# Routing of the last token groups on VectorE, and the first bucket's zeros written ahead of attention

**Profile.** How to read it: one execution, slowest core, us unless ns; L and a number is a source line. 1 busy time by engine, 2 the same in 40 slices (tenths; PEclk the granted TensorE clock), 3 DMA queues, 4 the chain that set the end, 5 groups by cost and what they waited for, 6 DMA issues and landing times.

```text
span 1472.6 us, 24919 instructions
## 1 busy us (share of the span) xinstructions
PE 1378.0 (94%) x9386; PEld 1229.0 (83%) x9387; DVE 602.4 (41%) x1065; ACT 465.0 (32%) x804; POOL 169.4 (12%) x300
## 2 busy tenths in 40 slices
PE   7985539999999999999999999999999999999996
PEld 6884539999999999998888888888888888888885
DVE  5653524634452553435343333424333343333422
ACT  3654513533342443333132222312222232222311
POOL 1442420000000000003610010101001010010101
PEclk9987669999999999999999999999999999999998
DMA  7776443643562552533020010100001010010000
GB/s 254 263 257 204 163 167 123 221 150 128 199 206 99 180 212 76 195 104 104 1 57 1 1 57 0 57 0 21 36 0 57 0 57 0 0 57 0 28 0 28
DMA packets 46179, 138.55 MB, mean 94 GB/s; under 512 B 6641, under 2 KB 6641, under 8 KB 46129
## 3 DMA queue, kind: packets, MB, share of 16 engines
q1 hardware_dynamic: 22944, 70.44, 14.2%
q0 software_dynamic: 15792, 52.74, 10.1%
q10 hardware_dynamic: 7392, 14.68, 2.9%
HBM read 94.57 MB, written 43.01 MB: 93 GB/s over the span
## 4 chain that ended last, share of the span: by engine, by line
PE 92%; issue 2%; DMA 2%; POOL 2%; DVE 1%; ACT 0%; POOLq 0%; SPq 0%; DVEq 0%
PE psum L940 28%; PE psum L942 27%; PE psum L941 27%; PE psum L876 2%; PE psum L950 2%; PE psum L928 2%; PE psum L887 1%; PE psum L894 1%; DMA stage<-in_w_stream 1%; PE psum L901 1%; POOL rows_dram L351 0%; DMA x_in<-rows_dram 0%; DMA rows_dram<-zeros 0%; ACT wa_hi L449 0%; POOL out L437 0%
## 5 line engine op out<-in xcount | busy, mean ns | idle before, releaser
L604 ACT ACTIVATE elu<-psum 128x512 f32<-128x512 f32 x144 | 86.1, 598 | 551.5 <-PE psum L942 551.5
L823 DVE TENSOR_SCALAR elu<-elu 128x512 f32<-128x512 f32 x144 | 61.9, 430 | 467.7 <-ACT elu L604 463.7
L940 PE MATMUL psum<-wa_hi,h_hi 128*128 128x512 f32 x576 | 225.3, 391 | 0.0
L942 PE MATMUL psum<-wa_hi,h_lo 128*128 128x512 f32 x576 | 224.3, 389 | 0.0
L941 PE MATMUL psum<-wa_lo,h_hi 128*128 128x512 f32 x576 | 224.2, 389 | 0.0
L942 PE MATMUL psum<-xs_hi,wb_lo 128*128 128x512 f32 x576 | 224.2, 389 | 0.0
L941 PE MATMUL psum<-xs_lo,wb_hi 128*128 128x512 f32 x576 | 224.2, 389 | 0.0
L940 PE MATMUL psum<-xs_hi,wb_hi 128*128 128x512 f32 x576 | 224.1, 389 | 0.0
L940 PE MATMUL psum<-xs_hi,wa_hi 128*128 128x400 f32 (+1 forms) x448 | 144.5, 322 | 6.4 <-issue 6.0
L940 PE MATMUL psum<-h_hi,wa_hi 128*128 128x400 f32 (+1 forms) x448 | 145.1, 324 | 0.0
L759 DVE SCALAR_TENSOR_TENSOR h_lo<-psum,h_hi 128x512 fp32r<-128x512 f32 x112 | 77.2, 690 | 164.1 <-ACT h_hi L525 164.1
(11 more groups left out here) (141 smaller groups left out, 1872.8 us busy)
## 6 DMA issues: line engine op xcount, KB each, us to landing
stage<-in_w_stream SPq DMA_DIRECT2D x80, 512.0 KB, 3.6
qk<-in_qk_t SPq DMA_DIRECT2D x36, 512.0 KB, 5.3
x_in<-rows_dram POOLq DMA_DIRECT2D x14, 1024.0 KB, 6.2
y_dram<-y_out ACTq DMA_DIRECT2D x14, 1024.0 KB, 6.4
v_in<-in_v SPq DMA_DIRECT2D x36, 260.0 KB, 3.9
rows_dram<-zeros POOLq DMA_DIRECT2D x9, 1024.0 KB, 7.6
x_in<-y_dram POOLq DMA_DIRECT2D x8, 1024.0 KB, 5.6
elu<-y_dram POOLq DMA_DIRECT2D x1, 1024.0 KB, 5.5
```

The lines of the kernel that those rows point to most:

```text
L604: act.activation(elu_e[f % 2], mid[f % 4][:, :], ACT.Exp).then_inc(e_made, 1)
L823: dve.tensor_scalar(elu_e[f % 2], elu_e[f % 2], 1.0, -1.0, ALU.min, ALU.add).then_inc(t_made, 1)
L940: pe.matmul(dst, a[0], b[0], start=first, stop=False)
L942: return pe.matmul(dst, a[1], b[0], start=False, stop=last)
```

**Timings so far.**

| what | value |
|---|---|
| median of 3 runs | 1477.19 us |
| lowest and highest | 1476.12 and 1482.43 us |
| time of the profiled execution | 1474.09 us |
| its span in the profile | 1472.6 us |
| TensorE busy | 1378.0 us (94%) |
| VectorE busy | 602.4 us (41%) |
| ScalarE busy | 465.0 us (32%) |
| GpSimd busy | 169.4 us (12%) |
| mean granted TensorE clock | 0.967 |

**Task.**

```python
def _attn_ref(q, k, v):                       # q, k, v: (8, 8, 576, 64)
    ...                                       # chunks of 64 positions attend within themselves
    scores = scale * np.matmul(q_c, k_c.transpose(0, 1, 2, 4, 3))
    scores = scores - np.max(scores, axis=-1, keepdims=True)
    attn = np.exp(scores)
    attn = attn / (np.sum(attn, axis=-1, keepdims=True) + 1e-09)
    out = np.matmul(attn, v_c)

def _moe_ref(x, w_gate, w_output_gate, w1, w2):   # x: (4608, 512), 8 experts, hidden 1024
    logits = x @ w_gate
    e_idx = np.argmax(logits, axis=1)
    ...                                           # probs: softmax of the logits
    gate_w = probs[np.arange(N), e_idx]
    eom = 1.0 / (1.0 + np.exp(-(x @ w_output_gate)))
    for e in range(E):
        mask = e_idx == e
        ...
        h = np.maximum(x[mask] @ w1[e], 0.0)
        ye = h @ w2[e]
        out[mask] = gate_w[mask, None] * eom[mask, e, None] * ye

def _moe2_ref(x, w_in, w_out):                    # hidden 2048
    h = x @ w_in
    g = np.where(h > 0.0, h, alpha * (np.exp(np.minimum(h, 0.0)) - 1.0))
    return (g @ w_out).astype(np.float32)
```

**Patch.** Three things change. `choose` and `place` of the last three groups (8 tiles) are issued on VectorE, in the middle of its iterations, with one reduction in place of the three folding additions; GpSimd keeps their scatters, each of which now waits for its group's row numbers. The first 512 rows of the first bucket are filled with zeros before the attention loop, and GpSimd waits for that fill. The fill behind the rows of the first bucket is issued after the load of its first block; how many fills each load waits for is read from a new table, `fills_before`, 16 for the first load and 32 + 16e for the others of expert e.

```diff
+    ON_POOL = len(GROUPS) - 3
...
+            chain.then(pool.iota(fills_before[:, :, :], pattern=[[16, E], [0, MOST]], base=32, channel_multiplier=0))
+            chain.then(pool.memset(fills_before[:, 0, 0:1], 16))
...
             def scatter(n):
                 pool.wait_ge(x_scaled_made, n + 1)
+                pool.wait_ge(rows_placed, next(g for g, (_, end) in enumerate(GROUPS) if n < end) + 1)
...
             pool.wait_ge(consts_made, 4)
+            pool.dma_start(rows_dram[0:T3, :].rearrange("(t p) d -> p t d", p=P),
+                           zeros[:, :].unsqueeze(1).to_broadcast([P, T3 // P, DM])).then_inc(fills, 16)
+            pool.wait_ge(fills, 16)
             for it in range(ITERS):
                 g = group_after(it, 5)
-                if g is not None:
+                if g is not None and g < ON_POOL:
                     choose(g)
                 g = group_after(it, 7)
-                if g is not None:
+                if g is not None and g < ON_POOL:
                     place(g)
...
-            fill_behind(0, pool.value_load(table[0:1, 0, COUNT:COUNT + 1], min_val=0, max_val=N))
             for i in range(SCATTERS):
                 pool.wait_ge(scattered[i], 16 * (TILES // SCATTERS))
 
             with pool.Fori(0, E) as e:
                 e = pool.snap(e)
                 first, extra_blocks = expert_table(pool, expert_row(e), (FIRST_BLOCK, EXTRA))
-                filled = pool.snap(e * 16 + 16)
                 with pool.Fori(0, extra_blocks + 1) as i:
                     waited = pool.snap((first + i) * (KC + FC) + 1)
                     row = pool.snap(e * BUCKET + position(pool, e, i))
+                    filled = pool.value_load(fills_before[0:1, bass.ds(e, 1), bass.ds(i, 1)].rearrange("p a b -> p (a b)"), min_val=16, max_val=16 * (E + 1))
                     pool.wait_ge(fills, filled)
                     pool.wait_ge(hi_made, waited)
                     pool.dma_start(x_in[:, :, :], rows_dram[bass.ds(row, T3), :].rearrange("(t p) d -> p t d", p=P)).then_inc(rows_loaded, 16)
+                    with pool.If(e + i < 1):
+                        fill_behind(0, pool.value_load(table[0:1, 0, COUNT:COUNT + 1], min_val=0, max_val=N))
+                    pool.engine_nop()
...
+            def choose(g):
+                t0, t1 = GROUPS[g]
+                k = t1 - t0
+                lg = logits[g % 2]
+                dve.wait_ge(one_hot_made, g + 1)
+                wait(dve, ranks_made, g - 1)
+                dve.tensor_copy(one_hot_b[g % 2][:, 0:k, :], one_hot[:, t0:t1, :]).then_inc(one_hot_b_made, 1)
+                wait(dve, z_made, g)
+                chain.then(dve.tensor_tensor(picked[:, 0:k, :], one_hot[:, t0:t1, :], lg[:, 0:k, E:2 * E], ALU.mult))
+                wait(dve, gate_exps_made, g)
+                dve.tensor_tensor(lowered[:, 0:k, :], lg[:, 0:k, 0:E], top[:, 0:k, :].to_broadcast([P, k, E]), ALU.subtract)
+                dve.tensor_reduce(gate_z[:, 0:k, 0], picked[:, 0:k, :], X_AXIS, ALU.add).then_inc(z_made, 1)
+
+            def place(g):
+                t0, t1 = GROUPS[g]
+                k = t1 - t0
+                dve.wait_ge(ranks_read, g + 1)
+                dve.wait_ge(rows_placed, g)
+                chain.then(dve.tensor_tensor(row_at[:, 0:k, :], ranks[:, 0:k, :], next_row[:, :, :].to_broadcast([P, k, E]), ALU.add))
+                dve.tensor_tensor(next_row[:, :, :], ranks[:, GROUP:GROUP + 1, :], next_row[:, :, :], ALU.add)
+                chain.then(dve.tensor_tensor(placed[:, 0:k, :], one_hot[:, t0:t1, :], row_at[:, 0:k, :], ALU.mult))
+                chain.then(dve.tensor_reduce(bucket_row[:, t0:t1], placed[:, 0:k, :], X_AXIS, ALU.add))
+                dve.tensor_copy(bucket_u[:, t0:t1], bucket_row[:, t0:t1]).then_inc(rows_placed, 1)
+
             def iteration(it):
                 n, m, c, s = it, it - 2, group_after(it, 5), group_after(it, 7)
...
                     dve.tensor_reduce(top[:, 0:k, 0], lg[:, 0:k, 0:E], X_AXIS, ALU.max).then_inc(top_made, 1)
+                if s is not None and s >= ON_POOL:
+                    place(s)
...
                     dve.tensor_tensor(one_hot[:, t0:t1, :], candidates[:, 0:k, :], winner[:, 0:k, :].to_broadcast([P, k, E]), ALU.is_equal).then_inc(one_hot_made, 1)
+                if c is not None and c >= ON_POOL:
+                    choose(c)
```

More of the change, by code:

```diff
@@ L102, in moe_kernel @@
         positions = sb("positions", [P, E, MOST], I32)
+        fills_before = sb("fills_before", [P, E, MOST], I32)
         wide_e = sb("wide_e", [P, E])
@@ L415, in _ @@
             pool.sem_inc(blocks_passed, 1)
-            pool.wait_ge(fills, 16 * (E + 1))
+            pool.wait_ge(fills, 16 * (E + 2))
             pool.wait_ge(blocks_passed, 3)
```

**Predicted.** The prediction took the hand-over from attention to the experts, a chain through GpSimd, as the place of the gain: 9.6 us saved less 1.5 us added, 8.1 us, giving 1469.0 us, 8 times in 10 between 1463 and 1475.5 us.

**Outcome.** Run time went down by 0.69%.

The changed kernel took 1466.72 us in the median of seven runs, against 1477.19 us before: a ratio of 0.9931, 95% interval 0.991 to 0.9952. The change makes the kernel faster by 0.5 to 0.7%, some 7 to 10 us.

A forecast was written before the change was run, and what follows sets the result against it.

The forecast's parts named there:

- Placing on VectorE: Hand-over from attention to experts: placing no longer queues behind GpSimd's scatters, so the table comes at 190.7 us, 5.3 us earlier.
- Taking the fill off the path: Hand-over, table to first load of rows: zero fill leaves the chain of 7.1 us; load issued 9.6 us earlier in all.
- about 1.5 us of register reads: GpSimd, between the last scatter and the first load of rows: the reads said to stay once the fill is gone.
- 1.5 us for the early fill: Start of attention: cost taken for writing 1 MB of zeros, about 7 us long, beside the input loads.
- The strongest way to the other side: Attention: early fill delays input loads and late weight pieces, VectorE delays its splits; some 1485 us; slower given 0.05.
- the forecast 8.1 us: Whole kernel: net gain, 9.6 us from the hand-over less 1.5 us for the early fill.

**Why the prediction was right in its sum and off in its parts.**

**The main cause.** The kernel became faster by 0.5 to 0.7% (1466.72 us, and 1470.55 us in a second set, against 1477.1 us) because the hand-over from attention to the experts became shorter: 43.2 us before, from the last attention tile's output step to the first expert matmul, and 37.6 and 35.9 us after, in two traces. Most of that is the routing on VectorE. With it alone the kernel took 1471.27 us, ratio 0.9962 (interval 0.9939 to 0.9985), and its hand-over was 5.7 us shorter; the time fell by 5.8 us. With the fill alone moved (the zeros for the first bucket written ahead of attention and not after the table) it took 1476.98 us, ratio 1.0001, and its hand-over was 0.7 us shorter. The experts and the dense layer play no part: from the first expert matmul to the end the eight traces have 1259.6 to 1260.2 us.

**Placing on VectorE, said to bring the table 5.3 us earlier: right.** The profile before showed GpSimd, on the path, placing a group only after the scatters of an earlier one, at 1.3 us each, while VectorE waited 5.24 us for the last placing. Working VectorE's order through, with its weight splits ahead of the placing, gave a last placing done 16.5 us after the last tile's output step began. In five traces it was done after 15.7 us, right behind a weight split as the working had it, and after 18.0 us in one where the granted clock was 0.50. From there the table took 5.0 us and not 4.4, as VectorE's scale factors come between. The table came 20.7 us after that step, where 20.9 was forecast and 26.2 us measured before.

**Taking the fill off the path, said to bring 4.3 us (9.6 in all, less the 5.3 of the table): this step failed.** It rested on "about 1.5 us of register reads" between the landing of the last scatter and the issue of the load. With the arithmetic and the issue they took 4.1 us, in both traces of the changed kernel. Table to load fell only from 7.1 to 4.8 and 5.3 us, which is 1.8 to 2.3 us. Before, three of these four reads ran while the fill was landing, and cost nothing (the load was issued 0.9 us after the fill had landed); with the fill gone they stood in the open, and the fourth, which reads the new table of fill counts, the change itself had added. That they were the cause is shown: with the changed kernel's first load written with constants and put ahead of the loop, so that it needs none of them, table to load was 1.8 us, and the load followed the scatter's landing by 0.8 us. The lesson was in the trace of before: one such read, ahead of the fill, cost 0.50 us and 0.19 us of GpSimd's sequencer, and the changed code has four of them before the load, with the arithmetic between. By the Trainium skill, DMA: Bandwidth & Descriptors, in the section on the anatomy of one DMA on the gpsimd path, a transfer takes about 2.0 us plus its bytes over 436 GB/s, an estimate of 4.4 us for the fill; the trace agrees, with 4.68 us. The load of the first rows, which moves as many bytes from DRAM, took longer than this estimate, 6.08 to 6.43 us in the eight traces. What the fill took was never in doubt, only what would be left when it was gone.

**1.5 us for the early fill: not contradicted, not settled.** With the fill alone moved the hand-over shrank by 0.7 us and the time by 0.1 us, which leaves 0.6 us for it, in an interval of some 2.7 us to either side. With the early fill cut to one row of zeros the changed kernel took 1466.76 us, which is the changed kernel's time or 3.8 us less, by which set one compares with. With four such fills it took 1473.56 us, which is 0.4 to 1.5 us for each further megabyte. The strongest way to the other side, that the early zeros push all loads and the late weight pieces back and cost more than they bring, did not come, even with 4 MB.

**Why 1469.0 us still held.** The hand-over was said to shrink by 9.6 us and shrank by 5.6 and 7.3 us. The measured gain, 10.5 us in one set and 6.5 us in the other, lies on both sides of the forecast 8.1 us. So the figure was met partly by luck: the two parts gave 2 to 4 us less than the sum had, and the first set of runs came out 3 to 5 us better than the traces account for. Everything behind the first expert matmul is ruled out, so these few microseconds lie in attention, whose last tile began its output step anywhere from 166.8 to 175.4 us in eight traces, or in hand-overs of runs that were not traced. They go with TensorE's granted clock: the first set has a mean of 0.968 and the second, 3.8 us slower, 0.965, and in all nine sets of runs, of whatever kernel, the slower runs are those with the lower mean clock (correlations of -0.75 to -0.97). Behind 212 us the clock was 1.00 in all eight traces, so the differences of the mean arise ahead of it. That the lower clock makes the time, and is not only found where attention waits longer, is not shown; two traces of one code with 0.68 and 1.00 from 20 to 30 us, 2.5 us apart at the fifth tile, speak for it.

**What to carry to other kernels.**

When something is to be taken off the path, list what runs in its shadow: register reads and address arithmetic that cost nothing behind a landing transfer cost 4.1 us in the open once it is gone, and a transfer with fixed addresses can go ahead of them. Work that waits behind a queue of scatters in one engine's fixed order is worth moving to an engine that sits idle for it, even if that engine has to do it between other work. Where single executions differ by as much as the change, cut each trace by marks and compare stretches.

**What the runs showed of the hardware.**

- Register reads on GpSimd's sequencer are dear: pieces of 0.15 to 0.51 us, 2.1 us for the four reads of the loop's head, and 4.1 us with their arithmetic and the issue of the load.
- The time of the changed kernel spreads from 1463.41 to 1475.22 us in nine runs. In eight traces, of this kernel and its variants, attention ends 8.6 us apart, while the 1260 us from the first expert matmul to the end vary by 0.6 us. The fastest five of all 60 runs with the routing on VectorE had a mean granted clock of 0.969 to 0.972, the slowest five 0.959 to 0.963.
- In attention TensorE's granted clock moves between 1.00 and 0.50 (2.4 and 1.2 GHz). Where it stayed at 0.50 to the end (140 to 180 us in the changed kernel's first trace) the table came 22.9 us and not 20.7 us after the last tile.
